# Exponentials left in PSUM, a new order of work at tile ends, and paced weight sums in a fused attention and feed-forward kernel

**Trace summary.** One profiled execution on the slowest core, in us unless ns is written; L12 is line 12 of the kernel. 1 busy time (PEld: TensorE's weight loads), 2 busy tenths in 40 slices (PEclk: granted clock), 3 DMA queues, 4 the chain that ended last, 5 costly groups with the idle time before them and its releaser, 6 DMA issues.

```text
span 1558.5 us, 20641 instructions
## 1 busy us (share of the span) xinstructions
PE 1517.3 (97%) x7564; PEld 1247.3 (80%) x7564; DVE 928.7 (60%) x1351; ACT 445.1 (29%) x780; POOL 277.5 (18%) x286
## 2 busy tenths in 40 slices
PE   7999989999999999999999999999999999999999
PEld 5677867878787778787878888878898888888987
DVE  6778888887887878778863233442542533525423
ACT  3322222322322323223223232322232322323221
POOL 5859788330000000000000002002002001020000
PEclk9999999999999999999999999999999999999999
DMA  7754654542222312222211010454565475556532
GB/s 220 212 147 131 208 195 167 191 139 53 65 80 55 89 42 76 66 52 92 54 42 55 1 53 29 158 202 179 188 228 217 149 283 196 197 188 263 209 125 109
DMA packets 101532, 210.56 MB, mean 135 GB/s; under 512 B 45152, under 2 KB 49248, under 8 KB 101472
## 3 DMA queue, kind: packets, MB, share of 16 engines
q1 hardware_dynamic: 93024, 176.18, 33.5%
q0 software_dynamic: 8448, 33.56, 6.3%
HBM read 161.48 MB, written 48.23 MB: 135 GB/s over the span
## 4 chain that ended last, share of the span: by engine, by line
PE 84%; DVE 10%; issue 4%; ACT 2%; DMA 1%; SPq 0%; DVEq 0%; ACTq 0%
PE ps L599 43%; PE ps L750 23%; PE ps L771 13%; DVE att L1114 2%; PE ps L655 2%; PE ps L627 1%; DVE g L1145 1%; ACT fr L852 1%; DVE fr L1152 1%; PE ps L614 1%; DVE att L1077 1%; DVE att L1086 1%; ACT att L862 1%; DVE att L1074 1%; DVE fr L1140 1%
## 5 line engine op out<-in xcount | busy, mean ns | idle before, releaser
L599 PE MATMUL ps<-fr 128*128 128x512 f32 x3648 | 872.4, 396 | 17.9 <-DVE fr L1140 9.0
L599 PEld LDWEIGHTS ps<-fr 128*128 128x128 f32 x3648 | 682.5, 190 | 178.8 <-issue 20.6
L750 PE MATMUL ps<-fr 128*128 128x448 f32 (+1 forms) x1680 | 354.7, 371 | 3.8 <-issue 3.8
L750 PEld LDWEIGHTS ps<-fr 128*128 128x128 f32 x1680 | 316.3, 189 | 39.6 <-issue 5.3
L771 PE MATMUL ps<-fr 128*128 128x512 f32 x864 | 199.4, 389 | 0.0
L376 POOL TENSOR_TENSOR att<-fr 128x896 f32<-128x896 f32 (+1 forms) x5 | 10.9, 2173 | 1016.7 <-DMA fr<-y_scratch 1016.7
L771 PEld LDWEIGHTS ps<-fr 128*128 128x128 f32 x864 | 162.2, 188 | 33.2
L1140 DVE TENSOR_TENSOR fr<-g,fr 128x512 fp32r<-128x512 f32 x144 | 114.3, 794 | 101.0 <-ACT fr L852 101.0
L1145 DVE TENSOR_TENSOR g<-g,ps 128x512 f32<-128x512 f32 x144 | 98.5, 684 | 119.7 <-ACT g L852 118.4
L852 ACT ACTIVATE fr<-g 128x512 fp32r<-128x512 f32 x144 | 91.0, 632 | 248.8 <-DVE g L1145 246.7
L852 ACT ACTIVATE att<-ps 128x448 f32<-128x448 f32 (+3 forms) x222 | 98.9, 461 | 217.3 <-PE ps L750 135.7
(11 more groups left out here) (71 smaller groups left out, 877.2 us busy)
## 6 DMA issues: line engine op xcount, KB each, us to landing
fr<-w_w_sums_scratch SPq DMA_DIRECT2D x80, 896.0 KB, 6.3
fr<-w_w_out_split_scratch SPq DMA_DIRECT2D x40, 512.0 KB, 8.4
w_w_sums_scratch<-fr POOLq DMA_DIRECT2D x16, 896.0 KB, 4.1
att<-in_k SPq DMA_DIRECT2D x32, 288.0 KB
att<-in_q SPq DMA_DIRECT2D x64, 144.0 KB, 3.8
att<-in_v SPq DMA_DIRECT2D x32, 288.0 KB
y_scratch<-io SPq DMA_DIRECT2D x36, 256.0 KB, 2.3
io<-x_scratch SPq DMA_DIRECT2D x8, 1024.0 KB, 5.3
```

Source lines behind the costliest of these rows:

```text
L599: last = pe.matmul(dst, s_, m_, start=start and j == 0 and e == 0, stop=stop and j == len(terms) - 1 and e == 2)
L750: done = pe.matmul(dst, st, mv, start=i < 3 and j == 0 and e == 0, stop=j == 1 and e == 2, skip_group_check=True)
```

**Starting point.**

| what | value |
|---|---|
| time, median of 3 runs (lowest, highest) | 1549.99 us (1547.82, 1559.25) |
| the profiled execution's own time | 1560.52 us |
| its span in the profile | 1558.5 us |
| mean granted PE clock, share of full speed | 0.991 |
| PE matmul busy | 1517.3 us, 97% of the span |
| DVE busy | 928.7 us, 60% |
| ACT busy | 445.1 us, 29% |
| POOL busy | 277.5 us, 18%, nearly all before 350 us |
| chain that ended last | PE 84%, DVE 10%, issue 4%, ACT 2%, DMA 1% |

**Computes.**

```python
# q, k, v: (8, 8, 576, 64); pool = 8, so 72 pooled keys for each head
k_p = k.reshape(B, H, 72, 8, 64).mean(axis=3)
v_p = v.reshape(B, H, 72, 8, 64).mean(axis=3)
scores = 64 ** -0.5 * np.matmul(q, k_p.transpose(0, 1, 3, 2))
attn = np.exp(scores - scores.max(-1, keepdims=True))
attn = attn / (attn.sum(-1, keepdims=True) + 1e-09)
x = np.matmul(attn, v_p)                    # then laid out as 4608 tokens x 512
h = x @ w_in                                # 512 -> 2048
y = np.maximum(0.01 * h, h) @ w_out         # 2048 -> 512
a, b = y @ w1, y @ w2                       # 512 -> 1024 each
out = (a * b @ w3) @ w_out2                 # 1024 -> 1024 -> 512
```

**Modification.** The exponential is written to the score banks in PSUM, one activation for each head, each after its own head's subtraction; the row sum and the normalization then read it there. DVE's shift goes head by head. At the last two steps of a tile the leaky maximum comes ahead of the splits of the next tile's input, and ACT's copy ahead of its own; the second part of the probabilities' transposes comes after that step, `pv` goes into the middle of `second`, and DVE's copies of the sums go between the next step's maximum and its low half. GpSimd's `prep` and `split_wf` wait for given steps. In the start phase the first pooling of the values comes after the first turn of w3, and the load of the values comes ahead of that of the first block of w_out2. The first load of `wf` moves behind the first group of the last part.

```diff
+        powers = ps[0:ROWS, SECOND:SECOND + 2, 0:U * SP].rearrange("p h (u c) -> p h u c", u=U)
...
             for n in range(2 * STEPS2):
+                tile, place = (0, n + 2) if n < 3 else divmod(n + 2, 5)
+                pool.wait_ge(first_done, STEPS * tile + 2 * place + 2)
                 prep(n)
...
             for f in range(STEPS2):
+                pool.wait_ge(first_done, STEPS * (4 + f // 4) + 2 * (f % 4) + 2)
                 split_wf(f)
...
             load_early("w3", 0)
-            load_early("w_out2", 0)
             sp.dma_start(raw_v[:, :, :], v_v[0:1, :, 0:2, :].rearrange("b p h n -> p (b h) n")).then_inc(qkv_in, DMA)
-            for n in range(1, 4):
+            for n in range(4):
                 load_early("w_out2", n)
...
-            sp.wait_ge(g_used, last + STEPS)
-            load_wf(0)
             store_tile(TILES - 1, y_rows(TILES - 1))
...
-                        if f == 0 and 2 * pair + half > 0:
-                            sp.wait_ge(rows_done, rows_before(2 * pair + half))
+                        if f == 0:
+                            if 2 * pair + half > 0:
+                                sp.wait_ge(rows_done, rows_before(2 * pair + half))
                             load_wf(half)
...
# PE
-            def second(s, slot, tile):
+            def second(s, slot, tile, between=None):
...
+                    if between and m == KT // 2:
+                        between()
...
-                    if attend and f % 4 in BETWEEN:
-                        stages[BETWEEN[f % 4]]()
-                    second(s, f, t)
+                    between = stages[BETWEEN[f % 4]] if attend and f % 4 in BETWEEN else None
+                    if between and f + 1 < STEPS:
+                        between()
+                    second(s, f, t, between if f + 1 == STEPS else None)
...
# ACT
             def exp(n):
-                act.wait_ge(shifted, n + 1)
-                act.activation(probs[:, :, :, 0:SP], probs[:, :, :, 0:SP], ACT.Exp).then_inc(exp_done, 1)
+                for h in range(2):
+                    act.wait_ge(shifted, 2 * n + h + 1)
+                    last = act.activation(powers[:, h], probs[:, h, :, 0:SP], ACT.Exp)
+                last.then_inc(exp_done, 1)
...
-            def step(s, b, scale):
+            def step(s, b, scale, between=None):
...
                 copy(g[:, b, :], ps[:, FIRST + b, :], scale).then_inc(a_copied, 1)
+                if between:
+                    between()
                 high_of_g(s, b)
...
-                    if f == STEPS - 2:
-                        high_of_tile(t + 1, s + 2)
...
-                    step(s + 1, (f + 1) % 2, LEAK)
+                    step(s + 1, (f + 1) % 2, LEAK, (lambda: high_of_tile(t + 1, s + 2)) if f == STEPS - 2 else None)
...
# DVE, shift and normalize
                 for h in range(2):
                     dve.tensor_reduce(row_max[:, h, :], banks[h], AX_X, ALU.max).then_inc(max_ready, 1)
-                for h in range(2):
                     dve.wait_ge(max_ready, 2 * n + h + 1)
-                    last = dve.tensor_tensor(probs[:, h, :, 0:SP], banks[h],
-                                             row_max[:, h, :].unsqueeze(2).broadcast_to([ROWS, U, SP]),
-                                             ALU.subtract)
-                last.then_inc(shifted, 1)
+                    dve.tensor_tensor(probs[:, h, :, 0:SP], banks[h],
+                                      row_max[:, h, :].unsqueeze(2).broadcast_to([ROWS, U, SP]),
+                                      ALU.subtract).then_inc(shifted, 1)
...
-                dve.tensor_reduce(row_sum[:, :], probs[:, :, :, 0:SP].rearrange("p h u c -> p (h u) c"),
-                                  AX_X, ALU.add).then_inc(sum_ready, 1)
+                dve.tensor_reduce(row_sum[:, :].rearrange("p (h u) -> p h u", h=2), powers, AX_X, ALU.add
+                                  ).then_inc(sum_ready, 1)
...
-                dve.tensor_tensor(probs[:, :, :, 0:SP], probs[:, :, :, 0:SP],
+                dve.tensor_tensor(probs[:, :, :, 0:SP], powers,
                                   row_inv[:, :, :].unsqueeze(3).broadcast_to([ROWS, 2, U, SP]),
                                   ALU.mult).then_inc(probs_ready, 1)
...
# DVE, steps
-            def leaky(s, b):
+            def leaky(s, b, between=None):
...
                 dve.tensor_tensor(g[:, b, :], g[:, b, :], ps[:, FIRST + b, :], ALU.max).then_inc(g_ready, 1)
+                if between:
+                    between()
                 low_of_g(s, b)
...
+                    if n == 0:
+                        pool_values(0)
                 if what == "qk":
                     copy_q(n)
-                    pool_values(n)
+                    if n:
+                        pool_values(n)
...
-                    if f == STEPS - 2:
-                        low_of_tile(t + 1, s + 2)
-                    if attend and j == 2:
+                    if attend and j == 2 and f < STEPS - 2:
                         turn_probs(n, 1)
                     if attend and j == 3:
                         copy_x(n)
-                    leaky(s + 1, (f + 1) % 2)
+                    between = {STEPS - 2: lambda: low_of_tile(t + 1, s + 2),
+                               STEPS - 1: lambda: copy_sums(t, STEPS * t + STEPS, True)}
+                    leaky(s + 1, (f + 1) % 2, between.get(f))
+                    if attend and f == STEPS - 2:
+                        turn_probs(n, 1)
...
-                copy_sums(t, STEPS * t + STEPS, True)
```

**Effect.** New time over old: 0.9875, so faster.

The changed kernel takes 1531.2 us in the median (1524.0 to 1532.8) against 1548.9 us, a ratio of 0.9875 with a 95% interval of 0.985 to 0.9899: 17.7 us or 1.1% faster by the medians, and 1.2% by the ratio, which was not taken from the two medians. The time lies inside the range that was given (1517 to 1544 us).

What follows compares the result with a forecast made beforehand. PE, busy 97% of the span, was taken to bound the kernel, so only its waits and slow stretches could be won back. The terms 14 + 5.4 + 2 - 1.4 = 20 us gave 1530 us, range 1517 to 1544 us.

Steps and rivals of the forecast that it cites:

- 14 us of the waits at tile ends go: Nine tiles' ends: with the leaky maximum first and `pv` inside `second`, 14 of PE's 16.6 us of waits go.
- pacing GpSimd, with the waits gone, ends two slow stretches of PE, 5.4 us: Tile ends: GpSimd's sums kept away and waits gone, two slow matmul stretches after waits go, 2 x 2.7 = 5.4 us.
- reading PSUM and the earlier pooling order give back 2 us in the start phase: Start phase: of PE's 5.5 us wait for the normalizing multiplication (up to 3.03 against 1.05 us), 2 us come back.
- the moved loads bring little: Moved loads: claimed to bring little, with no gain of their own in the sum.
- 1.4 us go to new waits: Whole kernel: 1.4 us taken off the gain for new waits.
- The way to the other side: Mid-tile: paced GpSimd sums slow DVE, PE waits about 1 us at 25 pairs, tile-end gain lost; 1572 us; slower by over 1%: 0.04.

**Why the prediction was right.**

**The main cause.** The change is faster mainly because PE hardly waits at tile ends any more: DVE's and ACT's new order makes the leaky maximum and the split of `g` ready before `second` needs them. From the first leaky maximum to the last, the nine tiles took 871.9 us in the changed kernel and 885.9 us in a kernel of 1543.8 us with the old tiles, 14.0 us less. The time of these tiles is PE's waits there plus what its lower clock cost: 10.8 us of waits and about 5.0 us of clock with the old tiles, 1.3 us and nothing in the changed kernel. The order does most of it. Added alone to the kernel before it brought the tiles to 875.8 us and the whole to 1541.9 us instead of 1550.5 us; with the old order put back alone the changed kernel took 1538.6 us instead of 1531.2 us, and its tiles 879.6 us. Next comes the later load of `wf` in the last part (6.0 us faster by itself, between 1.7 and 7.9 us), and then the exponentials in PSUM in the start phase (3.2 us lost when they went back to SBUF, with overlapping executions). The single gains do not add up, since the order and the pacing remove the same waits.

**That 14 us of the waits at tile ends go: the right mechanism, with a size from one long execution.** PE's waits there fell from 16.6 us to 1.3 us in the two profiles. But the profiled execution of the kernel before was the longest of its kernel; with only the `wf` load moved, and the tiles as before, there were 10.8 us. The usual saving is nearer to 9.5 us, and put back alone the order brought 7.0 us of waits back (8.3 us against 1.3 us) and 7.4 us of time.

**That pacing GpSimd, with the waits gone, ends two slow stretches of PE, 5.4 us: the size about right, the cause half wrong.** In the tiles the estimate is 5.0 us of clock won, against the 1543.8 us execution with the old tiles. Over whole executions TensorE's granted clock averaged 0.9947 in 24 before and 0.998 in 6 after, from different sessions; of spans of 1547 and 1528 us this is, as an estimate, 8.2 us lost before and 3.1 us after, 5.1 us won. But the pacing is not needed for it. Alone it made the kernel before 7.8 us faster; taken out of the changed kernel it cost nothing that shows in the time (1529.4 against 1531.2 us; its tiles took 873.4 us, 1.5 us more), and the clock there was 0.9985. GpSimd slowed four low halves at the first tile end to 5.96 us, where they took 2.49 us in the changed kernel, and either it must be kept away, or the maximum must not stand behind them. The clock fell from its upper level of 2.4 GHz to 1.2 GHz after PE had waited (at the first tile end of before, 12 matmuls in 5.49 us instead of 2.80 us at a granted clock of 0.50, after some 5 us of waits), and stayed up there when the waits went (1.00 from 195 to 215 us). The Trainium skill, TensorE: Matmul & The Clock Gate, section "What's actually happening", says that the number of matmuls that run slow at the start of a kernel varies between runs of the same kernel. These runs show such a variation over whole executions, with means of 0.990 to 0.998 for the kernel before; they do not show it for the start alone.

**That reading PSUM and the earlier pooling order give back 2 us in the start phase: about right on the average, by luck.** The multiplication now takes 1.05 us everywhere, where it took up to 3.03 us. But the small addition of 1e-9 still works in SBUF. In the profiled execution it started 0.07 us behind a GpSimd subtraction and took 2.29 us instead of 0.17 us, so that PE still waited 3.7 us and the first leaky maximum came at 103.1 us, hardly before the 103.6 us of the kernel before. With the exponentials alone it started 0.11 us ahead, took 0.17 us, and the maximum came at 97.1 us. Two more profiles agree: with the old order put back it started 0.28 us ahead and took 0.17 us, with the pacing taken out 0.20 us behind and took 2.16 us. This fits the two groups of the changed kernel's six executions, 1524.0 to 1524.4 us and 1531.1 to 1532.8 us, though none of the two short ones was profiled: two of six that are 7 us shorter make 2.3 us in the mean, and the prediction did not see that it comes all or nothing. With the row sums moved to PSUM as well, the addition started 0.31 us behind the subtraction and still took 0.17 us, and all four executions took 1523.2 to 1527.2 us; with the exponentials back in SBUF none of four was under 1530.7 us. The Trainium skill, SBUF — State Buffer, section "Who interferes with whom", says that VectorE and GpSimd share one pair of SBUF ports, that whichever starts first holds it for its whole instruction and the other waits, and that a VectorE instruction with at most one SBUF input outside the two-port modes does not contend. The trace agrees: the addition ended at 43.89 us and the subtraction at 43.86 us, and the multiplication with one input in PSUM took at most 1.055 us. As the addition has only one SBUF input, it must by that rule have run in a two-port mode, which no run here shows. The earlier pooling of the values and the load order were not tried by themselves; the 3.3 us wait for w3's low halves is gone in the changed kernel, with 3.5 us for GpSimd's low halves in place of 0.9 us, but the exponentials alone made the same exchange.

**That the moved loads bring little: the step that failed.** Before, PE waited 2.58 us behind the first group of the last part, because four loads of `wf` and the stores behind them went out ahead of the sums of weights that the second group needed, and its granted clock was 0.52 from 1024.3 to 1027.8 us. With this load alone moved the wait went, and the kernel took 1544.5 us against 1550.5 us, a gain between 1.7 and 7.9 us. The prediction had no term for it, and by luck it made good what the tile ends gave less than forecast, so that 1531.2 us came out so near to 1530 us.

**That 1.4 us go to new waits: hardly any was seen.** The changed kernel's profile has one of 0.4 us for a transfer, and the exchange in the start phase just named. The way to the other side, 1 us of wait at each of 25 pairs, did not come about: from 125 to 960 us PE waited 1.3 us in all. (25 us on top of 1550 us are 1575 us; how the 1572 us was reached is not said.)

Three things stay open: which of the moves that make up the new order matters most, since they were only tried together; what the `wf` load is worth in the changed kernel, since it was only moved in the kernel before; and how much of the gain of the whole each part has, since medians of one kernel differ by up to 2.6 us between sessions and single executions by several us.

**What to carry to other kernels.**

When PE is 97% busy, list the places where it waits one by one and ask which instruction of an in-order engine stands ahead of the needed one; putting the needed one first shortened the tiles more here than removing what slowed the others (10.1 against 5.3 us in single profiles), and made the latter unnecessary. Before sizing a term from one profiled execution, compare that execution's own time with the median: here it was 11.6 us above, and its waits at tile ends were half as large again as in an execution of 1543.8 us with the same tiles. A tiny VectorE instruction on the critical path can cost more than a large one when it meets a GpSimd instruction in SBUF (2.29 us here, where the multiplication took 1.05 us); put its operands in PSUM, or look at both engines' start times.

**What the runs showed of the hardware that was not expected.**

An addition on 96x12 elements took 0.17 us or 2.29 us, by whether it started 0.11 us ahead of or 0.07 us behind a GpSimd subtraction of 2.3 us; the executions of the changed kernel, in which this happened, fall into two groups 7 us apart. That is more than the 2.1 us of the instruction itself. Between the profile where it was held up and the one with the exponentials alone, PE's waits for normalized probabilities differ by 3.0 us (6.3 against 3.3 us), and slower matmuls followed: the granted clock was 0.91 from 40 to 60 us and 0.92 from 80 to 100 us, against 1.00 in both, which is about 3.4 us by an estimate from these shares. Together this is 6.4 us, and the first leaky maximum came 6.0 us later. In PSUM the same addition took 0.174 to 0.175 us in all 32 places.
